# Slots, roundings and sums at the seam of two blocks: a fourth buffer, other engines, another order

**Profile.** The page is one execution under the profiler, slowest core; times in us unless marked ns, Lnnn a source line. Parts: engine busy times, 40 slices in busy tenths (PEclk is TensorE's granted clock), DMA queues, the critical chain, the costliest instruction groups (busy, mean ns, idle before and its releaser), DMA issues.

```text
span 505.3 us, 7903 instructions
## 1 busy us (share of the span) xinstructions
PE 475.6 (94%) x2758; PEld 417.2 (83%) x2758; DVE 319.2 (63%) x706; ACT 274.5 (54%) x575; POOL 211.4 (42%) x294
## 2 busy tenths in 40 slices
PE   8999989999998899897679999999999999999997
PEld 6678868788886898896569998898989989899896
DVE  6887657877665667897166756666546565454632
ACT  4987778877784453453155535554354544445422
POOL 6435679865751349032142244422443423443200
PEclk9999999999999799898979999999999999999999
DMA  8894413333100020000420222102215022220003
GB/s 248 246 290 124 116 53 99 91 98 98 38 3 0 1 83 2 0 1 0 166 75 10 84 84 84 56 29 83 84 62 212 21 82 84 84 83 1 0 2 125
DMA packets 14937, 39.20 MB, mean 78 GB/s; under 512 B 1872, under 2 KB 1872, under 8 KB 14896
## 3 DMA queue, kind: packets, MB, share of 16 engines
q1 hardware_dynamic: 14736, 38.31, 23.9%
q10 hardware_dynamic: 160, 0.37, 0.3%
HBM read 35.53 MB, written 3.15 MB: 77 GB/s over the span
## 4 chain that ended last, share of the span: by engine, by line
PE 78%; DVE 8%; POOL 4%; ACT 4%; issue 3%; DMA 2%; SPq 0%; DVEq 0%; ACTq 0%; POOLq 0%
PE hidden_ps L1103 23%; PE hidden_ps L946 12%; PE even_ps L1126 9%; PE side_ps L1126 9%; PE odd_ps L1126 9%; PE odd_ps L929 4%; PE odd_ps L983 3%; PE odd_ps L899 3%; PE even_ps L888 2%; PE even_ps L983 2%; DVE u_slot_lo L1580 2%; PE side_ps L888 2%; PE side_ps L958 2%; ACT probs L1200 1%; POOL u_f L778 1%
## 5 line engine op out<-in xcount | busy, mean ns | idle before, releaser
L848 POOL TENSOR_TENSOR wo_lo<-w_raw,wo_hi 128x512 fp32r<-128x512 f32 x32 | 40.9, 1300 | 154.0 <-ACT wo_hi L1383 154.0
L1395 ACT ACTIVATE act_hi<-mix_c 128x384 fp32r<-128x384 f32 x64 | 33.6, 525 | 96.8 <-DVE mix_c L1762 96.6
L676 POOL TENSOR_SCALAR probs<-probs,exp_inv 128x232 f32<-128x232 f32 x88 | 46.9, 551 | 22.5 <-DVE exp_inv L1555 20.1
L1200 ACT ACTIVATE probs<-logits,low_logit 128x232 f32<-128x232 f32 x96 | 45.7, 478 | 5.8 <-DVE low_logit L1542 3.2
L1767 DVE TENSOR_TENSOR act_lo<-mix_c,act_hi 128x384 fp32r<-128x384 f32 x64 | 36.4, 572 | 16.4 <-ACT mix_c L1396 15.6
L1762 DVE TENSOR_TENSOR mix_u<-hidden_ps,mix_p 128x384 f32<-128x384 f32 x16 | 8.9, 558 | 54.7 <-PE hidden_ps L1103 54.4
L946 PE MATMUL hidden_ps<-w_in_hi,x_hi 128*128 128x512 f32 x96 | 41.5, 433 | 0.0
L946 PE MATMUL hidden_ps<-w_in_hi,x_lo 128*128 128x512 f32 x96 | 37.9, 395 | 0.0
L946 PE MATMUL hidden_ps<-w_in_lo,x_hi 128*128 128x512 f32 x96 | 37.6, 392 | 0.0
L1396 ACT ACTIVATE mix_c<-mix_c 128x384 f32<-128x384 f32 x64 | 32.5, 508 | 0.0
L1580 DVE TENSOR_TENSOR u_slot_lo<-u_f,u_slot_hi 128x1536 fp32r<-128x1536 f32 x14 | 28.4, 2042 | 5.3 <-ACT u_slot_hi L1264 5.3
(11 more groups left out here) (219 smaller groups left out, 1469.3 us busy)
## 6 DMA issues: line engine op xcount, KB each, us to landing
w_raw<-w SPq DMA_DIRECT2D x16, 1024.0 KB, 4.9
v_sb<-v_win SPq DMA_DIRECT2D x12, 448.0 KB
k_raw<-k_t SPq DMA_DIRECT2D x23, 232.0 KB, 3.7
out<-out_sb SPq DMA_DIRECT2D x12, 256.0 KB, 2.0
q_raw<-q_t SPq DMA_DIRECT2D x23, 128.0 KB, 3.5
w_in_raw<-w_in SPq DMA_DIRECT2D x4, 512.0 KB, 8.4
w_out_f<-w_out SPq DMA_DIRECT2D x4, 512.0 KB, 7.5
k_raw<-k_t ACTq DMA_DIRECT2D x1, 232.0 KB, 3.4
```

Source lines behind the costliest of these rows:

```text
L676: last = nc.gpsimd.tensor_scalar(probs[p][:, e, :], probs[p][:, e, :], exp_inv[:, p, e:e + 1], 0.0, ALU.mult, ALU.add)
L848: nc.gpsimd.tensor_tensor(wo_lo[j % 2][:, c, :], w2_raw[j % 2][:, c, BANK:2 * BANK], wo_hi[j % 2][:, c, :].bitcast(F32), ALU.subtract).the ...
L1200: last = nc.scalar.activation(probs[p][:, e, :], logits[b][:, e, :], ACT.Exp, scale=-1.0, bias=low_logit[:, b, e:e + 1], accum_out=exp_sum ...
L1395: nc.scalar.activation(act_hi[c][:, :], mix_c[c][:, :], ACT.Silu)
```

**Starting point.**

- median of 3 runs: 507.86 us (507.66 to 508.53)
- profiled execution: 507.11 us, its span 505.3 us
- PE busy: 475.6 us (94%)
- PEld busy: 417.2 us (83%)
- DVE busy: 319.2 us (63%)
- ACT busy: 274.5 us (54%)
- POOL busy: 211.4 us (42%)
- chain that ended last: PE 78%, DVE 8%, POOL 4%, ACT 4%, issue 3%, DMA 2%

**Reference program.**

```python
# q, k, v: (2, 8, 768, 64); windowed attention, 8 global keys and 96 local ones
a = softmax(scale * q @ k.T + bias, masked)        # per head
x = (a @ v) laid out as 1536 tokens x 512
h = x @ w_in                                       # 512 x 1024
solu = h * softmax(h)
ln = (solu - mean) / sqrt(var + 1e-6) * g_ln
x1 = ln @ w_out                                    # 1024 x 512
g = silu(x1 @ w2_in)                               # 512 x 2048
out = g @ w2_out                                   # 2048 x 512
```

**Patch.**

- A fourth slot for rounded activations lies where `w_in` stood; the order in which projects use the slots is a table (`SLOTS`), and slot 7 is filled before slot 6.
- Low parts of the `w_out` combinations: four are made on VectorE in halves, over steps 4 to 8, three on GpSimd in steps 7 and 8. The high parts are spread one to two a step. GpSimd's gains and sums stand at the head of its step, ahead of the normalisations.
- The third and the fourth sum of `u` are made on VectorE, but for the third sum of group 0.
- `slot_high(1)` and `slot_low(1)` go into the last step; project 0 is split into two halves, the second after the last step; project 4 comes before the last transposition.
- The load of W2's second piece waits for 12 projects instead of 14.
- The calls of ScalarE and VectorE behind the last step are reordered.

```diff
@@ -179,6 +178,8 @@
                                   ("w2_raw0", [P, 2, 2 * BANK], F32))
+    u_slots += [again(w_in_start + 4 * KD * GROUP, w_in_end, ("u_slot_hi3", [P, KH, HALF], F32R), ("u_slot_lo3", [P, KH, HALF], F32R))]
+    SLOTS = (0, 1, 2, 0, 1, 2, 0, 3, 2, 1, 0, 2, 1, 0)
     out_sb = again(w_in_start, w_in_end, *((f"out_sb{g}", [P, GROUP_TILES, BANK], F32) for g in range(GROUPS)))
@@ -495,7 +497,20 @@
+    SLOT_ORDER = (0, 1, 2, 3, 4, 5, 7, 6, 8, 9, 10, 11, 12, 13)
+
+    def slot_count(n):
+
+        return SLOT_ORDER.index(n) + 1
+
     WP_ORDER = (A11, A12, A22, S1, S3, S2, S4)
+    WP_HIGH_FIRST, WP_HIGH_SECOND = {5: A12, 6: S1, 7: S2}, {4: A11, 5: A22, 6: S3, 7: S4}
+    WP_LOW, POOL_WP_LOW = {4: A11, 5: A12, 6: A22, 7: S1}, (S3, S2, S4)
+
+    def wp_ready(eng):
+
+        eng.wait_ge(wp_done, len(WP_LOW))
+        eng.wait_ge(pool_wp_done, len(POOL_WP_LOW))
...
     def w_out_ready(eng):
@@ -641,7 +656,7 @@
                 elif j == 1:
-                    sp.wait_ge(project_done, 7 * GROUPS)
+                    sp.wait_ge(project_done, 12)
                 else:
@@ -775,35 +790,36 @@
                 b12 = u_block(g, T3)
-                nc.gpsimd.tensor_tensor(b12, u_block(g, B22), b12, ALU.subtract).then_inc(u_third_mixed, 1)
-
-            def mix_fourth_u(g):
-
-                pool.wait_ge(u_second_mixed, g + 1)
-                pool.wait_ge(slot_done, 7 * g + 5)
-                b21 = u_block(g, B21)
-                nc.gpsimd.tensor_tensor(b21, b21, u_block(g, T2), ALU.subtract).then_inc(u_fourth_mixed, 1)
+                nc.gpsimd.tensor_tensor(b12, u_block(g, B22), b12, ALU.subtract).then_inc(u_third_mixed[g], 1)
+
+            def wp_low(slot):
+
+                pool.wait_ge(wp_hi_done, WP_ORDER.index(slot) + 1)
+                hi, lo = (part[:, wp_at(slot), :].rearrange("p (k n) -> p k n", k=KH) for part in (wp_hi, wp_lo))
+                nc.gpsimd.tensor_tensor(lo, w_block(slot), hi.bitcast(F32), ALU.subtract).then_inc(pool_wp_done, 1)
...
             def step(i):
...
-                rstd(i - 2)
-                norm_u(i - 2)
-                normalise(i + 1, 0)
-                normalise(i + 1, 1)
                 if i in (3, 4):
...
                         apply_gain(c)
-                normalise(i + 1, 2)
-                normalise(i + 1, 3)
-                if i == 4:
+                elif i == 5:
                     sum_wp(S1)
-                elif i == 5:
                     sum_wp(S3)
+                elif i == 6:
                     sum_wp(S2)
-                elif i == 6:
+                elif i == 7:
                     sum_wp(S4)
+                    wp_low(S3)
+                elif i == 8:
+                    wp_low(S2)
+                    wp_low(S4)
                 elif i == 9:
                     mix_third_u(0)
+                rstd(i - 2)
+                norm_u(i - 2)
+                for p in range(PAIRS):
+                    normalise(i + 1, p)
@@ -853,10 +869,7 @@
             norm_u(T - 1)
-            mix_fourth_u(0)
             sum_weights(0)
-            mix_third_u(1)
-            mix_fourth_u(1)
             split_out_low(0)
@@ -959,30 +972,32 @@
-            def project(n):
+            def project(n, halves=(0, 1)):
...
                 w_slot, u_slot = PROJECT[i]
-                pe.wait_ge(slot_done, n + 1)
-                if n == 0:
-                    pe.wait_ge(wp_done, 7)
-                    pe.wait_ge(masked_done, PAIRS * TILES)
-                elif i in (2, 3):
-                    pe.wait_ge(project_kept, kept_count(g, {2: "part", 3: "seventh"}[i]))
-                if i > 2 or n > 6:
-                    before_g, before = (n - 2) // 7, (n - 2) % 7
-                    if before > 0:
-                        pe.wait_ge(project_mixed, project_mix_count(before_g, ("sum", "u3", "third", 11, 22, 21)[before - 1]))
-                hi, lo = u_slots[n % RING]
+                if 0 in halves:
+                    pe.wait_ge(slot_done, slot_count(n))
+                    if n == 0:
+                        wp_ready(pe)
+                        pe.wait_ge(masked_done, PAIRS * TILES)
+                    elif i in (2, 3):
+                        pe.wait_ge(project_kept, kept_count(g, {2: "part", 3: "seventh"}[i]))
+                    if i > 2 or n > 6:
+                        before_g, before = (n - 2) // 7, (n - 2) % 7
+                        if before > 0:
+                            pe.wait_ge(project_mixed, project_mix_count(before_g, ("sum", "u3", "third", 11, 22, 21)[before - 1]))
+                hi, lo = u_slots[SLOTS[n]]
                 at = wp_at(w_slot)
-                for m in range(2):
+                for m in halves:
                     for k in range(KH):
...
                                                     start=(k == 0 and q == 0), stop=(k == KH - 1 and q == 2))
-                last.then_inc(project_done, 1)
+                if 1 in halves:
+                    last.then_inc(project_done, 1)
...
             def step(i):
@@ -990,7 +1005,7 @@
                 if i == TILES - 1:
-                    project(0)
+                    project(0, (0,))
                 hidden(i - 1, 0)
@@ -1130,16 +1145,18 @@
             T = TILES
-            project(1)
+            project(0, (1,))
             for k in range(KD):
                 hidden(T - 1, k)
+            project(1)
             turn_u(T - 2, 0)
...
             project(3)
+            project(4)
             turn_u(T - 1, 0)
             turn_u(T - 1, 1)
-            for n in range(4, 12):
+            for n in range(5, 12):
                 project(n)
@@ -1251,8 +1268,10 @@
                     act.wait_ge(pv_done, PAIRS * TILES)
+                elif n == 7:
+                    act.wait_ge(hidden_done, TILES)
                 else:
-                    act.wait_ge(project_done, n - 2)
+                    act.wait_ge(project_done, max(m for m in range(n) if SLOTS[m] == SLOTS[n]) + 1)
                 if slot == B11:
@@ -1278,27 +1298,20 @@
             def step(i):
...
                 copy_probs_t(i, 0)
+                if i in WP_HIGH_FIRST:
+                    wp_high(WP_HIGH_FIRST[i])
                 square(i - 2)
...
                 exps(i + 1, 1)
+                if i == TILES - 1:
+                    slot_high(1)
                 copy_probs_t(i, 2)
...
                 exps(i + 1, 3)
-                if i == 4:
-                    wp_high(A11)
-                    wp_high(A12)
-                elif i == 5:
-                    wp_high(A22)
-                    wp_high(S1)
-                elif i == 6:
-                    wp_high(S3)
-                    wp_high(S2)
-                elif i == 7:
-                    wp_high(S4)
+                if i in WP_HIGH_SECOND:
+                    wp_high(WP_HIGH_SECOND[i])
                 elif i == TILES - 2:
                     slot_high(0)
-                elif i == TILES - 1:
-                    slot_high(1)
                 hidden_exp(i - 1)
@@ -1415,26 +1428,26 @@
             T = TILES
+            slot_high(2)
             keep_project(0, "part")
-            slot_high(2)
             square(T - 2)
             slot_high(3)
+            hidden_exp(T - 1)
             keep_project(0, "seventh")
+            copy_u(T - 2)
             slot_high(4)
-            copy_u(T - 2)
-            hidden_exp(T - 1)
             square(T - 1)
+            slot_high(5)
+            slot_high(7)
             load_silu()
-            slot_high(5)
+            slot_high(6)
             copy_u(T - 1)
-            slot_high(6)
-            slot_high(7)
+            slot_high(8)
             x_set_high(0, T3)
-            slot_high(8)
             slot_high(9)
             x_set_high(0, B11)
+            slot_high(10)
             keep_project(1, "part")
-            slot_high(10)
             x_set_high(0, B22)
@@ -1566,30 +1579,47 @@
-            def wp_low(slot):
+            def wp_low(slot, half):
...
                 hi, lo = (part[:, wp_at(slot), :].rearrange("p (k n) -> p k n", k=KH) for part in (wp_hi, wp_lo))
-                nc.vector.tensor_tensor(lo, w_block(slot), hi.bitcast(F32), ALU.subtract).then_inc(wp_done, 1)
+                ks = slice(half * KH // 2, (half + 1) * KH // 2)
+                last = nc.vector.tensor_tensor(lo[:, ks, :], w_block(slot)[:, ks, :], hi[:, ks, :].bitcast(F32), ALU.subtract)
+                if half == 1:
+                    last.then_inc(wp_done, 1)
...
             def slot_low(n):
...
                 g, slot = n // 7, PROJECT[n % 7][1]
-                dve.wait_ge(slot_hi_done, n + 1)
-                hi, lo = u_slots[n % RING]
+                dve.wait_ge(slot_hi_done, slot_count(n))
+                hi, lo = u_slots[SLOTS[n]]
                 nc.vector.tensor_tensor(lo[:, :, :], u_block(g, slot), hi[:, :, :].bitcast(F32),
...
             def mix_second_u(g):
...
-                dve.wait_ge(slot_done, 7 * g + 1)
-                dve.wait_ge(u_third_mixed, g + 1)
```

(80 more changed lines are left out.)

**Predicted.** TensorE was taken to bound the kernel except between attention and the second block, where it starves. Terms 6.5 + 8 + 5 + 1 = 20.5 us took 507.86 to about 487.5 us, range 481.5 to 496.

**Outcome.** The edit saved 6.2% of the run time.

The changed kernel takes 476.62 us (median of 4 runs, 476.5 to 476.7) against 508.19 us (507.66 to 508.66) beside it: ratio 0.9379, 95% interval 0.9363 to 0.9395.

What follows compares the result with a forecast made beforehand.

Steps and rivals of the forecast that it cites:

- the middle: Between the last attention step and the last block: removing TensorE's idle of 200:210 and 230:240 was counted as 5 us.
- the attention steps: Steps of the attention part: spreading the roundings may return 1 us, as GpSimd's extra work comes ahead of its normalisations.
- the first gap: Ahead of project 1: early rounding and half of project 0 remove 4.2 us idle and about 2.5 us slow matmuls; about 6.5 us.
- moved sum: Sums taken from GpSimd by VectorE: three of about 1 us each, with VectorE staying below TensorE's work there.
- strongest way to slower: Attention steps 3 to 8: GpSimd's roundings and sums delay probabilities some 2 us each; about 510 us; slower given 0.03.
- The W2 load: Second W2 piece, loaded after project 13: an earlier load hides behind product 12, giving 7 us plus 1 us of clock.

**Why the prediction was wrong.**

The kernel got 31.6 us faster (508.19 to 476.62), where 20.5 were forecast. The direction and the four places were right: the gap ahead of project 1, the load of W2's second piece, the middle between them, and the attention steps. The sizes of three terms were not, and one was far off.

**Main cause of the outcome.** TensorE bounds this kernel, and between the attention part and the second block it starved, waiting in turn for roundings, for sums and for a load, and ran at a lower clock behind the long waits. The change closes nearly all of it: TensorE is busy 98% of the span instead of 94%. On the kernel before, one part at a time, the W2 wait gave 10.3 us, the three sums moved from GpSimd to VectorE 8.1, the attention steps 5.4, the first gap's part 3.0. Going back to three slots in the changed kernel costs 4.6 us. These add up to 31.4 us, but the last was measured on the other kernel than the rest, so the agreement with 31.6 is in part luck; what is shown is that the W2 wait, the first gap's part and the attention steps together give 18.5 us, and all that remains 13.6.

**The middle: 5 us forecast, 13.6 measured. This is the step that failed.** The middle is the move of three sums of `u` from GpSimd to VectorE, the fourth slot and the new order of calls between the last step and the last block. The prediction priced it by TensorE's idle time in two stretches of 10 us, 4.8 us, and by next to nothing for the clock. Three things were missing. First, idle time and clock that the kernel before already showed: 2.0 us of idle from 220 to 230 us, and, an estimate from the rows, 3.5 us of slower matmuls behind the waits (project 7 took 6.02 us instead of 4.2, the first hidden product of the last block 2.28 instead of 1.30, project 12 4.81 instead of 4.17). Second, waits that the other parts bring to this place: with the W2 wait, the first gap's part and the attention steps changed and the middle as it was, TensorE waited 9.3 us in four waits, one of them, of 2.8 us, new; the changed kernel has one wait of 1.0 us there. Third, the fourth slot was not priced at all. With three slots and the new order the kernel took 4.6 us more, because slots 6 and 7 then wait for the same project.

**What a moved sum costs was wrong too.** The prediction took each moved sum as about 1 us of load for VectorE and the waiting as GpSimd's queue alone. The queue was real: VectorE stood idle for 3.47 us until GpSimd's third sum was done, though the project that waited behind it was 7, not 8. But GpSimd's sum and VectorE's operations with two inputs in SBUF also take turns: a low rounding beside a sum took 4.77 us instead of 1.75. In the chain of the kernel before, two sums of weights (2.21 and 2.22 us instead of 0.7), the third sum (4.99 instead of 3.50) and one rounding of an activation (3.32 instead of 0.86) are longer by 7 us in all; that is an estimate from these rows. The three sums moved alone on the kernel before gave 8.1 us, and put back on GpSimd in the changed kernel they cost 6.3. With a single one put back it was 2.8 us slower, though VectorE then had less to do, mostly by the clock that fell behind a wait 0.9 us longer. GpSimd work that nobody reads made it 3.5 and 4.2 us slower. Even the price was misread: the 1.02 us from the chain was only the part of that operation on the chain, and the whole takes 1.76 us. In all VectorE was busy 322.2 us after the change and 319.2 before, 3.0 us more for three more sums.

This agrees with the Trainium skill, "GPSIMD Engine Reference", section "Specifications", which has GpSimd's SBUF interfaces shared with VectorE and names contention with VectorE instructions that have two SBUF inputs. By that, the operations that read PSUM should be spared, and the traces agree: they stay at 0.94 to 0.95 us beside the same GpSimd work, and only rows with both inputs in SBUF grew.

**The attention steps: 1 us forecast, 5.4 measured.** The prediction gave the credit to the spread roundings and feared the new order of GpSimd's step, gains and sums ahead of the normalisations, as its strongest way to slower. It is the other way round: that order alone, on the kernel before, gives 4.6 us. The gains stood between normalisations and held them back, and with them everything of ScalarE's list down to a copy that the scores wait for; at the head of the step they fall into time in which GpSimd waited anyway (22.9 us for ScalarE ahead of its first call, in eight steps). TensorE's idle of 60 to 80 us, 2.4 us in the profile, was there to be read, but was not in the sum.

**The W2 load: 8 us forecast, 10.3 us measured alone on the kernel before and 10.7 when put back in the changed one.** That the load, allowed to start only when all 14 projects were done, kept TensorE waiting for 8.6 us was right, and the size nearly. The prediction expected dependent waits between mixes and products to remain; only about 1.2 us did (from 226.01 to 227.18 us in the chain).

**The first gap: 6.5 us forecast, 3.0 alone.** The part makes a rounding inside the last step and fills the gap ahead of project 1 with half of project 0. The gap of 4.2 us and 2.25 us of slow clock were measured as said, the clock by dummy matmuls in the gap, which made project 1 take 4.43 us instead of 6.68. But alone the part met a new wait of 2.8 us for the last tile, which the changed kernel, with project 4 ahead of that place, does not have. With the W2 wait and the attention steps it gives 18.5 us, where the three alone add up to 18.7, so it doesn't overlap with them. In the changed kernel only its split of project 0 was taken back: 2.0 us of idle and 1.7 us of slower clock come back, 3.8 us in all.

**What stays open.** Of the middle's 13.6 us, the sums and the fourth slot account for 10.9 when each is taken back in the changed kernel (6.3 and 4.6), and for 12.7 when the sums are taken as measured on the kernel before (8.1). How the sums' part divides between GpSimd's queue and the engines holding each other was not measured, nor what the reordered calls give by themselves, nor what three slots cost with slot 6 filled ahead of slot 7.

**What to carry to other kernels.**

Before pricing work that moves between GpSimd and VectorE, lay the rows of both over the same microseconds: a VectorE row with two SBUF inputs that is longer than its sisters of the same shape was held here each time by a GpSimd row beside it (4.77 us instead of 1.75), and then the move gives VectorE time back instead of taking it. Optional work goes where its engine waits, at the head of a step, not between two results that others wait for. And a gap on TensorE can cost its length and then the slower clock behind it: 2.0 us of idle cost 3.8 in the median, and 2.3 in the one execution in which the clock stayed up.

**What the runs showed of the hardware.**

- GpSimd and VectorE held each other both ways. GpSimd's statistic of a single column took 2.14 us beside a VectorE sum of two SBUF tensors (1.76 us from 172.62 us on), where it takes 0.55 us otherwise, and a product by a constant per row took 2.69 us beside a low rounding (1.75 us from 175.17 us on); in the changed kernel:

```profile
172.65 2.14 POOL L699 TENSOR_TENSOR stat<-stat 128x1 f32<-128x1 f32 x1
...
175.31 2.69 POOL L760 TENSOR_SCALAR solu<-solu,stat 128x1024 f32<-128x1024 f32 x1
```

- The last row has one input tensor and takes 1.20 us when VectorE is idle. I had not expected that one-input work on GpSimd holds VectorE as well (three rows longer by 0.9 us each): four such operations cost the kernel 4.2 us, two with two inputs 3.5 us.
- The granted clock's two levels are 1.2 and 2.4 GHz. Behind 4.2 us of idle 24 matmuls of 384 columns took 6.68 us instead of 4.19: in the kernel before they first start 0.32 us apart and then, from 170.9 us on, 0.17. Behind 2.0 us of idle a 5.65 us stretch took 7.36, behind a wait of 1.0 us in the changed kernel the clock stayed up (1.00), and behind waits of 1.9 and 2.0 us it fell to 0.83 in one stretch of 10 us; of the four executions of each of these two kernels (one sum on GpSimd; project 0 whole) one had a mean of 1.0 all the same. With the gap filled by matmuls whose result is not used the kernel got 1.8 us faster. The Trainium skill, "TensorE: Matmul & The Clock Gate", section "Part 1: The HAM clock gate (the "warmup" mystery)", says that the throttled state is the default and activity releases it; the traces agree.
